# Two output additions moved ahead of W1's low parts, with routing and operand steps redistributed, in an attention and two-MoE kernel

### What is the reference?

```python
def _moe2_ref(x, w_gate, w1, w2):          # x 2304x512, w1 8x512x1024, w2 8x1024x512
    N, D = x.shape
    E = w_gate.shape[1]
    logits = x @ w_gate
    P = np.exp(logits - logits.max())
    for _ in range(8):
        P /= P.sum(1, keepdims=True) + 1e-09
        P /= P.sum(0, keepdims=True) + 1e-09
        P *= N / E
    out = np.zeros((N, D), dtype=np.float32)
    for e in range(E):
        h = np.maximum(x @ w1[e], 0.0)
        out += P[:, e:e + 1] * (h @ w2[e])
    return out
```

### Which lines change?

- `add_out` takes the tiles that it adds. Where `leave_w1` stands before the additions, two additions (SOON) now stand ahead of it and four (LATER) behind it.
- The eight routing steps were done two at a time in units 2 to 5; they are now done two at a time in units 2 to 4 and one each in units 5 and 6. The first additions stand ahead of them.
- The first weighing of the accumulated outputs (`weigh_first`) of pair 0 moves from ahead of the additions of unit 6 to behind them; that unit's additions are then plain.
- Before the third pair, TensorE does both remaining down-projections and then the first up-projection of the third pair; VectorE builds the third pair's low parts in pieces between the additions.
- The low and high parts of the operands of the first two pairs are made in smaller pieces between the work of the gated layer, and two logit tiles are copied earlier.

```diff
--- before.py
+++ after.py
@@ -68,6 +68,7 @@
 OUT_BANK, ROUTE_BANK = 3, 7
 FPE = F2 // FU
 FPS = E * FPE
+ROUTE_FIRST, ROUTE_SECOND = {2: 0, 3: 2, 4: 4, 5: 6, 6: 7}, {2: 1, 3: 3, 4: 5}
 
 
 GV_FREE0, Y_READY0, Y_FREE0 = 2, 2 * DC, DC
@@ -744,11 +745,11 @@
                 for p in range(2):
                     k = 2 * n + p
                     up2(k + 1, n + p, 1 - p, (n + p) % 2)
-                    if 2 <= k <= 5:
-                        sum_columns(2 * (k - 2))
+                    if k in ROUTE_FIRST:
+                        sum_columns(ROUTE_FIRST[k])
                     down2(k, n, p, n % 2)
-                    if 2 <= k <= 5:
-                        sum_columns(2 * (k - 2) + 1)
+                    if k in ROUTE_SECOND:
+                        sum_columns(ROUTE_SECOND[k])
 
             def both_pairs(m, slot):
 
@@ -765,9 +766,9 @@
                 both_pairs(m, m % 2)
             up2(2 * FPS - 1, FPS - 1, 1, 1)
             down2(2 * FPS - 2, FPS - 1, 0, 1)
+            down2(2 * FPS - 1, FPS - 1, 1, 1)
             pe.wait_ge(x2_ready, 3 * OPS)
             up2(2 * FPS, FPS, 0, 0)
-            down2(2 * FPS - 1, FPS - 1, 1, 1)
 
             def last_pair(m, slot):
 
@@ -956,11 +957,13 @@
                     work1(2 * i + (NT1 * (U1 - 1) + a), a)
             s = NT1 * (U1 - 1)
             work1(s + 4, 0)
+            split_x2(0, 0, X_ORDER[:2])
             work1(s + 5, 1)
-            split_x2(0, 0, X_ORDER[:4])
+            split_x2(0, 0, X_ORDER[2:4])
             work1(s + 6, 0)
-            split_x2(0, 0, X_ORDER[4:])
+            split_x2(0, 0, X_ORDER[4:6])
             work1(s + 7, 1)
+            split_x2(0, 0, X_ORDER[6:])
 
             def copy_logits(tile):
 
@@ -968,11 +971,13 @@
                 nc.scalar.activation(logit_t[:, tile * TS:(tile + 1) * TS], ps[:, OUT_BANK + tile % 4, 0:TS], ACT.Copy
                                      ).then_inc(logit_copied, 1)
 
-            split_x2(1, 1, X_ORDER[:4])
+            split_x2(1, 1, X_ORDER[:2])
             work2(0, 0)
+            split_x2(1, 1, X_ORDER[2:4])
             copy_logits(0)
+            copy_logits(1)
             split_x2(1, 1, X_ORDER[4:6])
-            for tile in range(1, NTS):
+            for tile in range(2, NTS):
                 copy_logits(tile)
             split_x2(1, 1, X_ORDER[6:])
             for n in range(FPE):
@@ -1283,10 +1288,11 @@
                 lower_h(k, par, 0, 1, p1_c21[:], 4)
 
             COPY, ADD, WEIGH = range(3)
-
-            def add_out(k, par, pair, e, how):
-
-                for i in range(OUTS):
+            SOON, LATER = range(2), range(2, OUTS)
+
+            def add_out(k, par, pair, e, how, part=range(OUTS)):
+
+                for i in part:
                     dve.wait_ge(o_ready, OUTS * k + i + 1)
                     o, y = out_tile(OUTS * (pair % 2) + i), ps[:, OUT_BANK + (2 * par + i) % 4, :]
                     weight = prob[:, OUTS * pair + i, bass.ds(e, 1)]
@@ -1307,15 +1313,17 @@
                     work1(2 * i + (s + a), a)
                 for a in range(2):
                     add_y(2 * i + (s + a), 2 * i + a)
-            for a in range(2):
-                work1(s + 4 + a, a)
-            for a in range(2):
-                add_y(s + 4 + a, 4 + a)
-            leave_x2(0, 0, X_ORDER[:4])
+            work1(s + 4, 0)
+            leave_x2(0, 0, X_ORDER[:2])
+            work1(s + 5, 1)
+            add_y(s + 4, 4)
+            leave_x2(0, 0, X_ORDER[2:4])
+            add_y(s + 5, 5)
             work1(s + 6, 0)
-            leave_x2(0, 0, X_ORDER[4:])
+            leave_x2(0, 0, X_ORDER[4:6])
             work1(s + 7, 1)
             add_y(s + 6, 6)
+            leave_x2(0, 0, X_ORDER[6:])
             add_y(s + 7, 7)
 
             step = [0]
@@ -1335,6 +1343,7 @@
 
             def weigh_first(pair):
 
+                dve.wait_ge(o_free, OUTS * (2 * FPE - 1 - pair))
                 for i in range(OUTS):
                     o = out_tile(OUTS * pair + i)
                     last = nc.vector.tensor_scalar(o, o, prob[:, OUTS * pair + i, 0:1], None, ALU.mult)
@@ -1357,35 +1366,40 @@
                                                 col_sum[:, :].unsqueeze(1).to_broadcast([P, NTT, E]), ALU.mult))
                 chained(nc.vector.tensor_scalar(prob[:], prob[:], float(N) / E, None, ALU.mult))
 
-            leave_x2(1, 1, X_ORDER[:4])
+            leave_x2(1, 1, X_ORDER[:2])
             work2(0, 0)
-            leave_x2(1, 1, X_ORDER[4:])
+            leave_x2(1, 1, X_ORDER[2:])
             sum_logits()
             for n in range(FPE):
                 for p in range(2):
                     k = 2 * n + p
+                    how = COPY if n == 0 else WEIGH if k == 2 * FPE - 1 else ADD
                     work2(k + 1, 1 - p)
-                    if 2 <= k <= 5:
-                        norm_columns(2 * (k - 2))
-                        norm_rows(2 * (k - 2) + 1)
+                    if how == WEIGH:
+                        weigh_first(p)
+                    add_out(k, p, p, 0, how, SOON)
+                    if k in ROUTE_FIRST:
+                        norm_columns(ROUTE_FIRST[k])
+                        if ROUTE_FIRST[k] < SINKHORN - 1:
+                            norm_rows(ROUTE_FIRST[k] + 1)
                     if p == 0:
                         leave_w1(n + 1, (n + 1) % 2)
-                    if n == FPE - 1:
-                        weigh_first(p)
-                    add_out(k, p, p, 0, COPY if n == 0 else WEIGH if n == FPE - 1 else ADD)
+                    add_out(k, p, p, 0, how, LATER)
                     if k == 1:
                         dve.wait_ge(prob_ready, 2)
                         norm_rows(0)
-                    if 2 <= k <= 5:
-                        norm_columns(2 * (k - 2) + 1)
-                        if k < 5:
-                            norm_rows(2 * (k - 2) + 2)
+                    if k in ROUTE_SECOND:
+                        norm_columns(ROUTE_SECOND[k])
+                        norm_rows(ROUTE_SECOND[k] + 1)
+                    if k == 2 * FPE - 2:
+                        weigh_first(p)
 
             def both_pairs(m, slot, e):
 
                 work2(2 * m + 1, 1)
+                add_out(2 * m, 0, 0, e, WEIGH, SOON)
                 leave_w1(m + 1, 1 - slot)
-                add_out(2 * m, 0, 0, e, WEIGH)
+                add_out(2 * m, 0, 0, e, WEIGH, LATER)
                 work2(2 * m + 2, 0)
                 add_out(2 * m + 1, 1, 1, e, WEIGH)
 
@@ -1396,18 +1410,24 @@
             for m in range(FPS - FPE, FPS - 1):
                 both_pairs(m, m % 2, E - 1)
             work2(2 * FPS - 1, 1)
+            add_out(2 * FPS - 2, 0, 0, E - 1, WEIGH, SOON)
+            leave_x2(2, 0, X_ORDER[:2])
+            add_out(2 * FPS - 2, 0, 0, E - 1, WEIGH, LATER)
+            leave_x2(2, 0, X_ORDER[2:4])
             leave_w1(FPS, 0)
-            leave_x2(2, 0, X_ORDER)
-            add_out(2 * FPS - 2, 0, 0, E - 1, WEIGH)
+            add_out(2 * FPS - 1, 1, 1, E - 1, WEIGH, SOON)
+            leave_x2(2, 0, X_ORDER[4:6])
+            add_out(2 * FPS - 1, 1, 1, E - 1, WEIGH, LATER)
+            leave_x2(2, 0, X_ORDER[6:])
             work2(2 * FPS, 0)
             leave_w1(FPS + 1, 1)
-            add_out(2 * FPS - 1, 1, 1, E - 1, WEIGH)
 
             def last_pair(m, slot, e, how=WEIGH):
 
                 work2(m + (FPS + 1), 1 - slot)
+                add_out(m + FPS, slot, 2, e, how, SOON)
                 leave_w1(m + 2, slot)
-                add_out(m + FPS, slot, 2, e, how)
+                add_out(m + FPS, slot, 2, e, how, LATER)
 
             dve.wait_ge(slots_free, 16 * 2)
             last_pair(FPS, 0, 0, COPY)
```

### What did one profiled run look like?

How to read it: one execution, slowest core, us unless ns; L and a number is a source line. 1 busy time by engine, 2 the same in 40 slices (tenths; PEclk the granted TensorE clock), 3 DMA queues, 4 the chain that set the end, 5 groups by cost and what they waited for, 6 DMA issues and landing times.

```text
span 2186.1 us, 35161 instructions
## 1 busy us (share of the span) xinstructions
PE 2121.7 (97%) x12100; PEld 1930.9 (88%) x12100; DVE 1418.8 (65%) x2620; ACT 643.7 (29%) x1439; POOL 498.5 (23%) x445
## 2 busy tenths in 40 slices
PE   9999999999999899999999999999997999999999
PEld 8889999999988788888988888888886888888888
DVE  7897554554768766666666666666666666666666
ACT  7752222122332222222222222222232323323332
POOL 6631000000220111111111111111123343343432
PEclk9999999999999999999999999999998999999999
DMA  6400100000000010110011011101103121121121
GB/s 185 130 34 20 38 29 0 29 19 10 0 20 29 30 39 19 38 38 34 23 38 38 19 38 38 38 19 38 39 24 112 58 73 61 58 77 58 64 70 58
DMA packets 69871, 97.62 MB, mean 45 GB/s; under 512 B 4544, under 2 KB 43456, under 8 KB 69824
## 3 DMA queue, kind: packets, MB, share of 16 engines
q1 hardware_dynamic: 69824, 97.03, 13.7%
HBM read 92.29 MB, written 4.72 MB: 44 GB/s over the span
## 4 chain that ended last, share of the span: by engine, by line
PE 71%; DVE 16%; issue 6%; ACT 6%; DVEq 1%; ACTq 0%; DMA 0%; SPq 0%
PE ps L616 14%; PE ps L618 13%; PE ps L617 13%; PE ps L692 9%; PE ps L694 9%; PE ps L693 9%; DVE w_lo L1246 3%; ACT w_hi L909 3%; DVE acc L1300 2%; DVE h_lo L1259 2%; DVE p_c L1266 2%; DVE x L1253 1%; PE ps L539 1%; ACT w_hi L905 1%; PE ps L573 1%
## 5 line engine op out<-in xcount | busy, mean ns | idle before, releaser
L616 PE MATMUL ps<-w_hi,h_hi 128*128 128x512 f32 x1152 | 458.7, 398 | 44.1 <-DVE acc L1300 38.7
L692 PE MATMUL ps<-x,w_hi 128*128 128x384 f32 x1344 | 453.2, 337 | 4.1 <-DVE u_c L1266 4.1
L1300 DVE SCALAR_TENSOR_TENSOR acc<-ps,prob,acc 128x512 f32<-128x512 f32 x534 | 378.6, 747 | 121.1 <-PE ps L618 121.0
L618 PE MATMUL ps<-w_hi,h_lo 128*128 128x512 f32 x1152 | 452.9, 393 | 0.0
L694 PE MATMUL ps<-x,w_lo 128*128 128x384 f32 x1344 | 452.4, 337 | 0.0
L617 PE MATMUL ps<-w_lo,h_hi 128*128 128x512 f32 x1152 | 452.1, 392 | 0.0
L693 PE MATMUL ps<-x,w_hi 128*128 128x384 f32 x1344 | 451.7, 336 | 0.0
L616 PEld LDWEIGHTS ps<-w_hi,h_hi 128*128 128x128 f32 x1152 | 217.3, 189 | 113.1 <-DVE acc L1300 64.1
L466 POOL TENSOR_TENSOR w_lo<-w_raw,w_hi 128x1024 fp32r<-128x1024 f32 x64 | 185.4, 2897 | 547.9 <-ACT w_hi L917 547.9
L692 PEld LDWEIGHTS ps<-x,w_hi 128*128 128x128 f32 x1344 | 253.8, 189 | 10.7 <-DVE u_c L1266 5.1
L452 POOL TENSOR_TENSOR w_sum<-w_raw 128x256 f32<-128x256 f32 x64 | 48.5, 758 | 930.7 <-DMA w_raw<-w 930.7
(11 more groups left out here) (130 smaller groups left out, 2995.4 us busy)
## 6 DMA issues: line engine op xcount, KB each, us to landing
w_raw<-w SPq DMA_DIRECT2D x128, 512.0 KB, 3.5
v_t<-v_win SPq DMA_DIRECT2D x16, 384.0 KB, 4.7
k_t<-kT SPq DMA_DIRECT2D x16, 288.0 KB, 3.1
q_pad<-qT SPq DMA_DIRECT2D x32, 144.0 KB, 4.3
result<-acc SPq DMA_DIRECT2D x5, 768.0 KB, 3.6
w_raw<-w_gate SPq DMA_DIRECT2D x6, 512.0 KB, 3.8
w_raw<-w_val SPq DMA_DIRECT2D x6, 512.0 KB, 4.8
w_raw<-w_out SPq DMA_DIRECT2D x6, 512.0 KB, 5.7
```

The lines of the kernel that those rows point to most:

```text
L616: nc.tensor.matmul(dst, wh, xh, start=(m == 0), stop=False)
L618: last = nc.tensor.matmul(dst, wl, xh, start=False, stop=(m == n - 1))
L692: nc.tensor.matmul(dst, hi, x_hi, start=(opens and c == 0), stop=False, skip_group_check=True)
L1300: nc.vector.scalar_tensor_tensor(out=o, in0=y, scalar=weight, in1=o, op0=ALU.mult, op1=ALU.add).then_inc(o_free, 1)
```

### How fast was the old version?

| what | value |
|---|---|
| time, median of 3 runs | 2188.95 us (2188.53 to 2190.07) |
| profiled execution | 2187.94 us, span 2186.1 us |
| TensorE matmul (PE) busy | 2121.7 us (97%) |
| VectorE (DVE) busy | 1418.8 us (65%) |
| ScalarE (ACT) busy | 643.7 us (29%) |
| GpSimd (POOL) busy | 498.5 us (23%) |
| mean granted TensorE clock | 0.993 of full speed |
| idle of PE ended by an addition, L1300 | 38.7 us |

### What was expected?

TensorE was taken to bound the stage, 97% of the span busy, unless VectorE frees an output bank late. 42 + 4 + 9 = 55 us, so 2188.95 - 55 = 2134 us; range 2121 to 2148 us.

### What happened to the run time?

The edit saved 2.4% of the run time.

The change makes the kernel faster: 2137.28 us (median; 2135.89 to 2138.14) against 2188.74 us (2187.23 to 2190.07) for the kernel before, run beside it. The ratio is 0.9764, 95% interval 0.9748 to 0.9781. The profiled execution after took 2135.89 us, with a span of 2134.1 us against 2186.1 us: 52.0 us less.

What follows compares the result with a forecast made beforehand.

Steps and rivals of the forecast that it cites:

- Main cause: Units with W1's low parts: the fifth output tile waits 0.72 us for the first addition; 59 units, 42 us gained.
- The start of the third pair: Two down-projections cover most of TensorE's 12.0 us wait for an addition, but a new wait appears; net gain 4 us.
- the remaining wait: Start of the third pair: about 4 us left of the 12.0 us that TensorE waits for an addition.
- a new one: Next up-projection of the third pair waits for W1's low parts, 6 to 7 us, perhaps with another spell at half clock.
- The front stage: Waits for weighing additions and first sums shrink, with part of the lost clock, less new lateness of routing steps; 9 us gained.
- waits for weighing additions: Front stage: TensorE's 7.0 us of waits for weighing additions shrink, since weighing and operands no longer stand in front.
- The waits for the first sums: Front stage: TensorE's 4.1 us of waits for the first sums shrink, since weighing and operands no longer stand in front.
- the lateness that the prediction had allowed for: Front stage: new lateness of the routing steps, taken off within the 9 us gain, with no size of its own.
- The other side: Low parts too late for the next up-projection in every unit, by 0.8 us or more: about 2196 us; slower 0.03.

### Why was the prediction right, and where a term missed?

**Main cause, forecast and shown.** In the kernel before, VectorE wrote W1's low parts ahead of all six output additions in 57 of the units 10 to 95. The six output tiles share four PSUM banks, so the fifth tile's first matmul waited for the first addition. Such a unit took 16.2 us and one without low parts 15.5 us. With two additions ahead of the low parts every one of the units 10 to 63 takes 15.5 us, and over the whole kernel the idle time ahead of the down-projections' matmuls fell from 44.1 to 1.6 us. Put alone into the kernel before, these two lines took it from 2187.78 to 2151.85 us, 35.9 us.

**That term was mis-sized: 42 us forecast, 35 us measured.** The forecast took 59 units of 0.72 us. The traces give 18.1 us in units 10 to 63 and 17.2 us in units 66 to 95. Three steps made it too large. Two units too many were counted, since the routing's units and the third pair's first ones are their own cases (1.4 us). The 0.72 us was the difference of the two kinds of unit at one place; averaged over the 54 units of the first two pairs a unit with low parts gained 0.67 us (18.1 us over 27 units), or 2.9 us less over 57 units. And in the third pair the later low parts ran into GpSimd's W2 step in all 30 units and ended 2.2 us later for it: in 18 units still 0.2 us ahead of the next up-projection, in 12 too late for it, and these stayed at 15.7 us or more. With one addition ahead instead of two the low parts start 0.5 us or more sooner in the unit, ahead of that step, and units 66 to 95 take 465.8 instead of 468.7 us, 2.9 us. The sum is 42.5 - 1.4 - 2.9 - 2.9 = 35.3 us. The forecast looked at the order on VectorE and at the deadline, and not at what the moved operation would run beside.

**The start of the third pair: 4 us forecast, 4.7 us measured.** The prediction put the remaining wait at 4 us and a new one at 6 to 7 us, behind the first up-projection, since the down-projection that used to stand between the two up-projections was moved ahead. The trace has 3.0 and 6.7 us, and the clock falls to half by the end of the second. With only this start put back, units 64 and 65 took 47.9 instead of 43.5 us. So a wait of 12.0 us that vanished is worth less than 5 us. The size came out, but not from the prediction's terms: 12.0 us less 4 us less 6 to 7 us leaves 1 to 2 us, and the rest had no price of its own, with half clock named on both sides. What brought it is a second wait of the old start, 1.8 us for an addition in the next down-projection, which the rows read for the prediction did not hold and which went too. The waiting fell from 13.9 to 9.7 us, 4.2 us; the clock gave little back, as 15 matmuls started at half clock in either kernel. That the 4 us nearly met the 4.7 us was in part luck.

**The front stage: 9 us forecast, 12.1 us measured by the traces** (2.4 us up to the second unit, 9.7 us in units 2 to 9). Weighing the first outputs no longer stands ahead of unit 6's additions, so the 2.9 us wait and the half clock behind it (0.50 from 745 to 750 us before, 1.00 after) went, and the unit that held them fell from 21.5 to 17.1 us. Of the 7.0 us of waits for weighing additions that the prediction put here, 2.5 us are seven waits of 0.36 us in units 10 and on, which the term above had counted already, and 1.6 us are still there after the change. In their place went a wait that the prediction had left out, 4.7 us for the plain additions of the routing's units, which stood behind the routing steps or the low parts:

```profile
PE ps L616 <- DVE acc L1298: 4.7, 4, 1.2
```

The waits for the first sums fell from 4.1 to 3.1 us, since one of 3.6 us ahead of unit 1 went, while those in the routing's units rose from 0.6 to 3.1 us, the lateness that the prediction had allowed for. Over units 2 to 9 all waits together fell from 10.0 to 4.7 us. So the 9 us was near the 12.1 us with its parts wrong, one counted twice and one missing; that too was luck in part.

The first of the units shows a gain that was given back: its hidden tile is done 7.0 us sooner (617.3 to 610.2 us), but the unit behind it takes 22.8 instead of 18.1 us, as TensorE waits for the copied logits and then runs at half clock. This loss does not belong to the new front alone: with the two additions alone changed and the old front kept, the same unit took 21.3 us. The 2.4 us that remain are not well resolved: two executions with the old front reached that point at 635.4 and 638.5 us, four with the new one at 632.0 to 633.2 us. No kernel was run with the parts of the front taken singly, so how the 9.7 us split between the earlier additions, the spread routing and the moved weighing is open; in the traces 4.4 of them stand in the unit that the moved weighing left.

**The other side, told but not reached.** The strongest way to a slower kernel was low parts that miss the next up-projection. The prediction priced it at 2196 us, which leaves out its own gains of 4 and 9 us: 59 units late by 0.8 us lose 47 us against the 42 us gained, and with the 4 and 9 us kept that makes about 2181 us. With two additions ahead the low parts end about 6 us into a down-projection of 8.2 us in the first two pairs, and 2 us later, hard at its end, in the third. With all six ahead the kernel took 2401.65 us (one execution): 3.0 us of waiting for the low parts in each of 57 units, and 1.6 us more a unit with a lower clock. So the order has a window. One addition ahead is enough for the banks (2134.13 us, against 2137.28 us with two, of which the traces show 2.9 us in the third pair), two fit in the first two pairs and are at the edge in the third, six don't fit.

The sum was 42 + 4 + 9 = 55 us and came out as 35.3 + 4.7 + 12.1 = 52.1 us. The time, 2137.28 us, lies 3 us above the forecast and inside its range; one term too large by 7 us and one too small by 3 us partly cancelled, which is luck. The main cause was right: it brought 35 of the 52 us.

### What carries over to other kernels?

Where an engine both frees buffers and prepares operands for the next stage, write down both deadlines inside one period and put first just as much freeing as the first deadline asks for: here one addition of six. Judge a moved operation also by what it will run beside on its new place. And a long wait that is covered is worth only what the next one in line leaves: look for the work that used to stand between two dependent stages before counting the whole wait.

### What did the runs show of the hardware?

- **VectorE and GpSimd hold each other up, and the later starter pays.** The pair of low parts took 1.03 us when it ran ahead of GpSimd's W2 step and 3.22 us when that step began during it, and all of the difference fell on the pair's second operation, which started 0.1 us behind the step: 2.62 instead of 0.42 us. The step took 2.45 us in this case and 3.43 us where it started 0.05 us behind a VectorE operation of 1.22 us. The Trainium skill, in "SBUF — State Buffer", section "Who interferes with whom", says that a VectorE instruction with two SBUF inputs contends with a GpSimd instruction that reads SBUF, and that the order of issue decides who is blocked; these timelines agree.
- **A wait of the same length may or may not cost clock.** After 3.0 us of waiting at the start of the third pair the granted clock stayed at 1.00; after waits of 3.1 us with all six additions ahead it was 0.66 and 0.79 in the 5 us behind them; after 6.7 us it was 0.50. The Trainium skill, in "TensorE: Matmul & The Clock Gate", section "What's actually happening", describes two levels, 1.2 and 2.4 GHz, set by how busy TensorE has been lately; the rows agree with two levels, and a mean between them is a window that holds some of each.
- **The clock fell where TensorE was nearly always busy, but with narrow matmuls.** The 36 matmuls of 8 columns that turn the logits run from 615.5 to 622.1 us in the kernel after, behind a wait of 1.9 us. The windows there:

```profile
615.00:620.00 5.00, 4.53 (x27) 4.54 (x28) 0.98 (x2) 1.15 (x3) 0.00 (x0) 0.68 0.01 3
620.00:625.00 5.00, 5.00 (x20) 5.00 (x21) 0.61 (x2) 0.49 (x1) 0.38 (x1) 0.50 0.00 0
```

The second window is at half clock (the column ahead of the last two) with TensorE busy throughout. This goes with the longer unit that gave the early gain back. The kernel before runs the same 36 matmuls behind a wait of 0.7 us; there the mean clock from 610 to 640 us is 0.89 in one execution and 0.77 in one of the kernel with the two additions alone changed, against 0.83 in the kernel after. So the fall comes with either front and differs from run to run. Whether the narrow matmuls or the short waits ahead of them brought it was not tried.
